# Attention block moved one product earlier in each quad, and reordered vector, scalar and DMA work at four places of a float32 transformer-like chain

## What was changed

In each quad the attention block stands between P3 and P2 of the next quad instead of behind that P2, and VectorE's `add(C11, n + 1)` stands between the two halves of `attention(n)`, behind `gate(C22, n)`. At the first two quads of batches 1 to 3, `relu`, `gate` and store of the last C21 block of the batch before come first, and the load of the keys moves behind the store of C11. In the fold, the first w3 tile is loaded and rounded in two halves, chunks 2 to 4 of the attention are loaded one step earlier, and up-units 4 and 5 are loaded later, in the first quad. In the last quad of the up-projection the splits of the down-projection's weights and operands (`unit_high`, `unit_low`, `down_high`, `down_low`) come ahead of most `relu` and `gate` work, eight operands instead of five are made there, and three loads of B12 are issued earlier.

The diff, with context cut:

```
+        w3_begun = sem("w3_begun")
         w3_loaded = sems("w3_loaded", W3_SLOTS)
...
-            for n in range(FOLD_NO["w3", 3] + 1):
-                if n != FOLD_NO["w_out2", 0]:
-                    load_fold(n)
+            sp.dma_start(w3_raw[:, w3_at(0), LO, 0:256], w3_d[0, :, 0:256]).then_inc(w3_begun, 16)
+            sp.dma_start(w3_raw[:, w3_at(0), LO, 256:512], w3_d[0, :, 256:512]).then_inc(w3_loaded[0], 16)
+            for n in range(FOLD_NO["w3", 1], FOLD_NO["w3", 3] + 1):
+                load_fold(n)
             sp.dma_start(consts[:, :], consts_d).then_inc(consts_loaded, 16)
...
                     load_chunk(1)
-                if k in (4, 6, 8):
-                    load_chunk(k // 2)
-                if k == 9:
-                    load_chunk(5)
-                if k in (1, 3, 5, 7, 8, 9):
-                    load_unit(UP_UNIT + (1, 3, 5, 7, 8, 9).index(k))
+                if k in (3, 5, 7, 9):
+                    load_chunk(k // 2 + 1)
+                if k in (1, 4, 6, 8):
+                    load_unit(UP_UNIT + (1, 4, 6, 8).index(k))
...
                     load_chunk(CPB)
-                    load_unit(UP_UNIT + 6)
-                    load_unit(UP_UNIT + 7)
-                if n == LAST - 6:
-                    sp.wait_ge(x_lo, 7 * BATCH)
-                    sp.dma_start(unit_stage[:, LOADED_OPS, :], w_dn[STAGED_UNIT - DOWN_UNIT]
-                                 ).then_inc(weights_loaded[STAGED_UNIT % 8], 16)
-                if LAST - 6 <= n:
-                    load_unit(DOWN_UNIT + n - (LAST - 6))
-                if more and q < CPB - 1:
+                    for unit in range(4, 8):
+                        load_unit(UP_UNIT + unit)
+                if more and q < CPB - 1 and (b == 0 or q != 1):
                     load_v(chunk + 1)
...
                 elif b > 0 and q == 0:
+                    store_g(C21, n - 1)
                     store_g(C12, n - 1)
...
                 else:
+                    if n == LAST:
+                        sp.wait_ge(stage_lo, 1)
+                        load_raw(B12, 0, range(3))
                     if b > 0 and q == 1:
-                        store_g(C21, n - 2)
                         store_g(C11, n - 1)
+                        if more:
+                            load_keys(chunk)
+                            load_v(chunk + 1)
+                            load_q(chunk + 1)
                         store_g(C22, n - 1)
...
                         store_g(C12, n - 1)
+                    if n == LAST - 6:
+                        sp.wait_ge(x_lo, 7 * BATCH)
+                        sp.dma_start(unit_stage[:, LOADED_OPS, :], w_dn[STAGED_UNIT - DOWN_UNIT]
+                                     ).then_inc(weights_loaded[STAGED_UNIT % 8], 16)
+                        load_unit(DOWN_UNIT)
+                    if n == LAST:
+                        store_g(C21, n - 1)
                     store_g(C11, n)
-                    if n > 0:
+                    if 0 < n < LAST:
                         store_g(C21, n - 1)
+                    if LAST - 6 <= n < LAST:
+                        load_unit(DOWN_UNIT + n - (LAST - 7))
                     store_g(C22, n)
-                if more and q < CPB - 1:
+                if more and q < CPB - 1 and (b == 0 or q > 0):
                     load_keys(chunk + 1)
...
-            sp.wait_ge(stage_lo, 1)
-            load_raw(B12, 0, range(3))
             store_g(C12, LAST)
...
                 for w, x in PASSES:
-                    if (w, x) == (HI, HI):
-                        pe.wait_ge(fold_hi, FOLD_NO["w_out2", 0] + 1)
-                    else:
+                    if (w, x) != (HI, HI):
                         pe.wait_ge(fold_lo, FOLD_NO["w_out2", 0] + 1)
...
+                        if (w, x) == (HI, HI) and row in (0, 2):
+                            pe.wait_ge(fold_hi, 2 if row == 0 else 3)
                         last = nc.tensor.matmul(ps[:, row, :], w3_parts[:, slot, w, row * P:(row + 1) * P],
...
                 up(n, 3)
-                if n < LAST:
-                    up(n + 1, 2)
                 if b < BATCH - 1 and q == 0:
...
                     attn_out(CPB * (b + 1) + q - 1)
+                if n < LAST:
+                    up(n + 1, 2)
                 up(n, 4)
...
             down(dn, 2, 0)
-            pe.wait_ge(gate_done[C21], LAST + 1)
+            pe.wait_ge(gate_done[C21], LAST)
             for p, b in DOWN[2:]:
+                if (p, b) == (1, 1):
+                    pe.wait_ge(gate_done[C21], LAST + 1)
                 down(dn, p, b)
...
-            for n in range(FOLD_NO["w3", 5] + 1):
+            act.wait_ge(w3_begun, 16)
+            nc.scalar.copy(w3_parts[:, w3_at(0), HI, 0:256], w3_raw[:, w3_at(0), LO, 0:256]).then_inc(fold_hi, 1)
+            fold_piece(FOLD_NO["w_out2", 0])
+            act.wait_ge(w3_loaded[0], 16)
+            nc.scalar.copy(w3_parts[:, w3_at(0), HI, 256:512], w3_raw[:, w3_at(0), LO, 256:512]).then_inc(fold_hi, 1)
+            for n in range(FOLD_NO["w3", 1], FOLD_NO["w3", 5] + 1):
                 fold_piece(n)
...
                     snap(C22, n)
+                    relu(C21, n - 1)
                     relu(C12, n - 1)
...
                     relu(C11, n)
-                    relu(C21, n - 1)
                     relu(C22, n)
...
+                    down_high(dn, 1)
+                    snap(C12, n)
+                    snap(C22, n)
+                    unit_high(STAGED_UNIT - 3)
+                    down_high(dn, 2)
+                    unit_high(STAGED_UNIT - 2)
+                    down_high(dn, 3)
                     relu(C12, n - 1)
-                    snap(C12, n)
-                    down_high(dn, 0)
-                    snap(C22, n)
-                    down_high(dn, 1)
-                    unit_high(STAGED_UNIT - 2)
-                    down_high(dn, 2)
-                    down_high(dn, 3)
+                    unit_high(STAGED_UNIT - 1)
+                    staged_high()
+                    nc.scalar.copy(weights[:, STAGED_UNIT % 8, LATE_OPS, HI, :], unit_stage[:, LATE_OPS, :]
+                                   ).then_inc(stage_hi, 1)
+                    down_high(dn, 4)
+                    down_high(dn, 5)
                     relu(C21, n - 1)
                     relu(C11, n)
-                    unit_high(STAGED_UNIT - 1)
-                    staged_high()
+                    down_high(dn, 6)
                     relu(C22, n)
+                    down_high(dn, 7)
                     continue
...
                     snap(C12, n)
-                    relu(C12, n - 1)
-                    snap(C22, n)
+                    if b == BATCH - 1:
+                        snap(C22, n)
+                        relu(C12, n - 1)
+                    else:
+                        relu(C12, n - 1)
+                        snap(C22, n)
                     if b == BATCH - 1:
...
                 snap(C11, n + 1)
+                if n == LAST - 1:
+                    down_high(dn, 0)
                 if 1 <= n <= 4:
...
                     decay_state(CPB * (b + 1) + q - 1)
-                if LAST - 5 <= n:
+                if LAST - 5 <= n < LAST - 1:
                     unit_high(DOWN_UNIT + n - (LAST - 5))
...
-            down_high(dn, 4)
-            nc.scalar.copy(weights[:, STAGED_UNIT % 8, LATE_OPS, HI, :], unit_stage[:, LATE_OPS, :]).then_inc(stage_hi, 1)
             relu(C12, LAST)
...
-            for x_no in range(5, 4 * len(DOWN)):
+            for x_no in range(8, 4 * len(DOWN)):
                 for p, after in ((5, 3), (6, 7)):
...
                     attn_chunk(c + 1)
-                unit_sums(c)
+                if c < 4:
+                    unit_sums(c)
...
                     attn_chunk(CPB * (b + 1) + q)
-                if n in (0, 1):
-                    unit_sums(UP_UNIT + 6 + n)
+                if n < 4:
+                    pool.wait_ge(up_done[1], n + 1)
+                    unit_sums(UP_UNIT + 4 + n)
                 if n == LAST - 6:
...
                     source = out2_at((out2_raw, w3_raw), j, LO)
-                dve.wait_ge(fold_hi, n + 1)
+                dve.wait_ge(fold_hi, max(n, 1) + 2)
                 nc.vector.tensor_tensor(lo, source, hi.bitcast(F32), ALU.subtract).then_inc(fold_lo, 1)
...
                     attn_probs(CPB * (b + 1) + q)
+                add(C11, n + 1)
                 if b < BATCH - 1 and 1 <= q <= CPB:
...
-            for n in range(FOLD_NO["w3", 4]):
+            for n in range(FOLD_NO["w3", 4] + 1):
                 fold_piece(n)
             attn_probs(0)
-            fold_piece(FOLD_NO["w3", 4])
             fold_piece(FOLD_NO["w3", 5])
...
                     x_low(4, b)
+                    gate(C21, n - 1)
+                    add(C22, n)
                     gate(C12, n - 1)
-                    add(C22, n)
                     gate(C22, n - 1)
                     add(C12, n)
-                    add(C11, n + 1)
```

(49 more changed lines are left out.)

## What the kernel has to compute

```
def _attn_ref(q, k, v):                      # 4 batches, 8 heads, 768 tokens, 64 wide
    gamma = 1.0 - 2.0 ** (-5.0 - np.arange(H, dtype=np.float32))
    scale = 1.0 / np.sqrt(D)
    for t in range(S):
        state = gamma[None, :, None, None] * state + np.einsum('bhd,bhe->bhde', k[:, :, t], v[:, :, t])
        y[:, :, t] = scale * np.einsum('bhd,bhde->bhe', q[:, :, t], state)

def _moe_ref(x, w_in, w_out):                # 3072 x 512, inner width 2048
    h = x @ w_in
    g = np.where(h >= 1, h, np.where(h <= -1, 0.0, (h + 1) ** 2 / 4))
    return g @ w_out

def _moe2_ref(x, w1, w2, w3, w_out):         # 3072 x 512, inner width 1024
    h = ((x @ w1) * (x @ w2)) @ w3
    return h @ w_out

x = attention, transposed to (tokens, 512);  x = _moe_ref(x, ...);  return _moe2_ref(x, ...)
```

## Where the time went without the edit

| what | value |
|---|---|
| median of 3 runs | 942.79 us |
| the profiled execution's own time | 944.04 us |
| its span | 942.2 us |
| PE busy | 925.0 us (98% of the span) |
| PEld busy | 901.3 us (96%) |
| DVE busy | 678.6 us (72%) |
| ACT busy | 518.9 us (55%) |
| POOL busy | 135.8 us (14%) |
| chain that ended last | PE 89%, DMA 4%, DVE 3%, ACT 2%, issue 1% |
| PE idle within 0 to 69 us (fold) | 5.27 us |
| PE idle within 78.5 to 145 us (quads of batch 0) | 0.09 us |
| PE idle within 145 to 221, 221 to 297, 297 to 373 us | 2.10, 2.28, 4.41 us |

### One profiled run, no edit

How to read it: one execution, slowest core, us unless ns; L and a number is a source line. 1 busy time by engine, 2 the same in 40 slices (tenths; PEclk the granted TensorE clock), 3 DMA queues, 4 the chain that set the end, 5 groups by cost and what they waited for, 6 DMA issues and landing times.

```text
span 942.2 us, 19499 instructions
## 1 busy us (share of the span) xinstructions
PE 925.0 (98%) x7858; PEld 901.3 (96%) x7858; DVE 678.6 (72%) x945; ACT 518.9 (55%) x854; POOL 135.8 (14%) x140
## 2 busy tenths in 40 slices
PE   8999999999999998999999999999999999999998
PEld 7779998999999998999999999999999999999998
DVE  5687796676668779979677598776455454798874
ACT  4638877777778997544444445534232243455443
POOL 1654000100001451000000021720000004100000
PEclk9999999999999999999999999999999999999999
DMA  9947545744644775173522634531321125345421
GB/s 334 333 144 233 180 141 158 222 153 144 195 142 132 225 248 175 53 268 101 179 90 82 230 93 166 179 108 61 102 67 52 59 74 181 129 176 194 147 105 67
DMA packets 78649, 144.17 MB, mean 153 GB/s; under 512 B 7520, under 2 KB 47200, under 8 KB 78560
## 3 DMA queue, kind: packets, MB, share of 16 engines
q1 hardware_dynamic: 76752, 140.58, 44.5%
q10 hardware_dynamic: 1808, 2.36, 0.7%
HBM read 90.48 MB, written 52.43 MB: 152 GB/s over the span
## 4 chain that ended last, share of the span: by engine, by line
PE 89%; DMA 4%; DVE 3%; ACT 2%; issue 1%; SPq 1%; POOL 1%; ACTq 0%; DVEq 0%
PE ps L739 46%; PE ps L817 36%; PE ps L727 2%; PE ps L668 1%; PE ps L636 1%; PE ps L675 1%; PE ps L643 1%; DMA g_scratch<-g_last 1%; DMA q_cols<-in_chunks 1%; DMA out_raw<-in_w_out 1%; DMA raw_regions<-in_w_dn 1%; DMA g_scratch<-g_buf 1%; ACT u_buf L998 0%; ACT g_last L998 0%; DVE out_parts L1330 0%
## 5 line engine op out<-in xcount | busy, mean ns | idle before, releaser
L739 PE MATMUL ps<-x_parts,weights 128*128 128x384 f32 x2688 | 474.2, 335 | 1.1 <-ACT g_buf L1009 0.9
L739 PEld LDWEIGHTS ps<-x_parts,weights 128*128 128x128 f32 x2688 | 464.8, 188 | 5.0 <-ACT g_buf L1009 1.9
L817 PE MATMUL ps<-x_parts,weights 128*128 128x384 f32 x2016 | 351.4, 334 | 3.5 <-DVE x_parts L1475 2.5
L817 PEld LDWEIGHTS ps<-x_parts,weights 128*128 128x128 f32 x2016 | 349.2, 188 | 5.3 <-DVE x_parts L1475 3.4
L1022 ACT CAST x_parts<-raw 128x768 fp32r<-128x768 f32 x168 | 139.7, 837 | 159.0 <-PE ps L817 139.9
L1475 DVE TENSOR_TENSOR x_parts<-raw,x_parts 128x768 fp32r<-128x768 f32 x168 | 162.1, 968 | 60.5 <-ACT x_parts L1022 60.0
L1079 ACT COPY p_buf<-ps 128x384 f32<-128x384 f32 x96 | 46.1, 480 | 139.9 <-PE ps L739 139.9
L1537 DVE TENSOR_TENSOR p_buf<-ps,p_buf 128x384 f32<-128x384 f32 x96 | 53.2, 555 | 85.2 <-PE ps L739 85.2
L1454 DVE TENSOR_TENSOR raw<-raw 128x768 f32<-128x768 f32 x96 | 91.7, 957 | 0.8
L1273 POOL TENSOR_TENSOR raw_regions<-raw_regions 128x256 f32<-128x256 f32 x25 | 26.6, 1066 | 435.9 <-DMA raw_regions<-in_w_up 204.6
L1437 DVE SCALAR_TENSOR_TENSOR g_buf<-g_buf,u_buf 128x384 f32<-128x384 f32 x96 | 59.8, 631 | 24.0 <-ACT u_buf L1000 23.2
(11 more groups left out here) (82 smaller groups left out, 638.8 us busy)
## 6 DMA issues: line engine op xcount, KB each, us to landing
raw<-g_scratch SPq DMA_DIRECT2D x64, 384.0 KB, 4.6
g_scratch<-g_buf SPq DMA_DIRECT2D x96, 192.0 KB, 2.9
keys<-in_chunks SPq DMA_DIRECT2D x24, 512.0 KB, 5.1
p_scratch<-p_buf SPq DMA_DIRECT2D x64, 192.0 KB, 1.9
raw<-p_scratch SPq DMA_DIRECT2D x32, 384.0 KB, 5.1
raw_regions<-in_w_up SPq DMA_DIRECT2D x14, 512.0 KB, 4.9
v_rows<-in_chunks SPq DMA_DIRECT2D x24, 256.0 KB, 5.1
q_cols<-in_chunks SPq DMA_DIRECT2D x24, 256.0 KB, 5.4
```

The costliest lines, as they stand in the source:

```text
L739: last = nc.tensor.matmul(ps[:, bank, 0:TB], weights[:, region, op, w, kc * P:(kc + 1) * P], x_parts[:, slot, x, kc * TB:(kc + 1) * TB], s ...
L817: last = nc.tensor.matmul(ps[:, lo + mp, 0:TB], weights[:, region, op, w, mp * P:(mp + 1) * P], x_parts[:, slot, x, jj * TB:(jj + 1) * TB] ...
```

## On the chip

Change in run time: +0.53%.

The changed kernel takes 947.71 us (median of 5 runs, 947.44 to 948.34) against 942.79 us before (5 runs): a ratio of 1.0053, 95% interval 1.0038 to 1.0067. It is slower, where 938.0 us was forecast. The profiled execution took 947.96 us, with a span of 946.2 us.

What follows compares the result with a forecast made beforehand. TensorE, busy 925.0 of 942.2 us, was taken as the bound, with only its waits (8.6 us) to win: 5.8 us won, plus 0.3 for the split tile, less 1.3 for new holes, 4.8 net; 938.0 us, range 935.2 to 941.6.

Steps and rivals of the forecast that it cites:

- 1.3 us for new holes: Earlier attention block: VectorE's C21 gate, about 0.3 us to spare, may be late in quad 5; 1.3 us taken off.
- the last quad, counted with 2.3 us won: Start of the down-projection: waits of 2.5 + 1.0 us, of which reordering takes 2.3 of 3.5, VectorE being almost always busy.
- the fold, counted with 1.6 us won: Fold: earlier chunk gives back the 1.3 us q_cols wait; splitting the first w3 tile may give 0.3.
- 1.7 us won of 2.9: Starts of batches 1 and 2: of 2.9 us waited before the attention scores, 1.7 won and 1.2 kept.
- the keys landing 1.3 us too late: Batch start: keys, issued about 3 us later, land near 158.5; the moved attention block wants them near 157.2.
- The mechanism, store g_last first: Batch start: g_last, gated and stored before the next keys, is out about 5 us earlier and its wait goes.
- 0.5 us of 0.9: Start of batch 3: about 0.5 us of the 0.9 us wait is given back.
- 1.3 us for q_cols: Fold: the attention chunk loaded earlier gives back the whole 1.3 us wait for q_cols.
- 0.3 for the split first tile: Fold: loading and rounding the first w3 tile in two halves may give 0.3 us.
- The strongest way to a slower time: Earlier block meets C21 gates and C11 adds 0.5 us late in most of 21 quads: some 9 us; slower, chance 0.04.

## Looking back

### Why the prediction was wrong

**The main cause.** The change was slower (947.71 against 942.79 us) because of the new place of the attention block, together with the order that it brought for VectorE. With the block and its VectorE order put back, and all else of the change kept, the kernel took 940.61 us, 7.1 less. With that place alone put into the kernel before, it took 950.54 us, a ratio of 1.0087 (1.0054 to 1.0121). The prediction took off 1.3 us for new holes behind the earlier block. That term is the step that failed first: in the trace of the kernel with the place alone, the 32 quads take 6.0 us more. Waits marked "issue" are mixed into these numbers (1.4 us at 182.8 us in the changed kernel's profile, which a kernel with the block in its new place can also lack), so the 7.1 us aren't the block's to the last tenth. Two more terms failed: the last quad, counted with 2.3 us won, lost 1.25 us, and the fold, counted with 1.6 us won, ended 0.36 us later. With the last quad's orders alone put back the kernel still took 947.02 us, so they aren't what made the change slower than the kernel before; with the block and these orders both put back it took 938.23 us.

**Where the place costs.** First, at the three exits from a batch. VectorE's `x_low`, the low part of the next batch's first operand, which used to run before the attention work at 134.10 us, now stands behind `add(C11)`, the scaling of y and four sums, and runs at 138.93; `add(C11)` itself waits 1.25 us for a P2 that TensorE now runs behind the block. TensorE's first product of the next batch waits 0.68 us and comes 0.92 us late, three times, 2.8 us. With x_low alone put ahead again the kernel took 944.59 us. The prediction does not name this reordering, so it counted nothing for it. The Trainium skill says ("TensorE: Matmul & The Clock Gate", section "Architectural detail: the array is 16x 32x32, not 1x 128x128") that the queues of ScalarE and VectorE are strict FIFO; the trace agrees: ScalarE had begun its half of that operand at 134.34 us, and x_low, ready by about 135.2, still ran at 138.93, behind every instruction listed ahead of it. Second, in quad 5 of batch 0 VectorE is behind with a weight split of 2.02 us and the C21 gate ends 0.85 us too late for the earlier block (0.97 us lost). The prediction named this place, with about the right cause, inside its 1.3 us. Third, at the starts of batches 1 and 2 the block meets a gate or a load of keys that hasn't moved with it, so that P2 stands behind the hole and not before it: at the first start 1.0 us in the changed kernel (20.05 us between two marks, 19.04 with the block put back), at the second 0.5 us.

**The new orders at the batch starts.** The forecast was 1.7 us won of 2.9, with the keys landing 1.3 us too late. The changed kernel waits 0.76 and 0.32 us for the keys, and the two starts are 1.25 and 1.21 us shorter than before (0.84 us of the second is a shorter wait marked "issue", which leaves 1.6 us for both, near the 1.7). The mechanism, store g_last first, was right: it is stored at 149.94 in place of 152.54 us, though TensorE is 2.4 us later there, and no wait for it is left at these starts. For the keys the working was off and the total near: they are issued at 155.57 us, 5.1 us later than before and not 3, but TensorE is late as well, and waits 0.76 us and not 1.3. Without the moved block these orders shorten the stretch of the first start by 2.3 us (19.04 in place of 21.31 us), so these orders alone are worth more than was forecast, and the block took a part of it away.

**Batch 3.** 0.5 us of 0.9 was forecast, and 0.53 us was won.

**The last quad.** 2.3 of 3.5 us was forecast as won. Up to the 73rd matmul of the down-projection (at 367.9 us in both kernels) TensorE had made good all of the 2.7 us by which it was late in the last quad, and then it lost 3.9 us. The prediction stopped at the first waits. The gate of C21 of quad 30 went behind the weight splits, from 356.27 to 364.23 us; g_last's one buffer then held up its store, the next gate (363.91 to 371.26 us) and the five loads behind it, and VectorE, which had been full, stood idle for 1.57 us. What VectorE loses there comes back nowhere before 401 us. With the old orders in the last quad, the stretch from there to 401 us took 51.5 to 51.7 us, with the new ones 52.8 to 53.0 us; this part of the change cost about 1.3 us. It is the same kind of wait as the one the change removes at the batch starts.

**The fold.** 1.3 us for q_cols and 0.3 for the split first tile were forecast. The q_cols wait fell from 1.33 to 0.17 us, and that gain is in the trace. The split tile's isn't: TensorE's first matmul of the fold starts 1.29 us earlier (4.88 in place of 6.17 us), but a wait of 0.74 us for the parts of w_out stands at 15.87 us, and there TensorE is 0.18 us later than before. At 56.1 us it is 0.80 us ahead; then comes the wait of 2.53 us marked "issue" at 60.30 us (below), and the fold ends 0.36 us later than before. Five profiled kernels that share the new start and the new loads differ by 2.0 us at the end of the fold. With the old loads put back the wait was 0.18 us, but that is a single profile, so whether the new loads cause it is open.

**The other side.** The strongest way to a slower time was given as 947 us, by gates and adds late in most of the 21 quads. The time came out there, but not so: in the quads between the first and last of each batch the earlier block costs nothing (9.51 us a quad in both kernels). Nearly all is lost at the irregular ones.

### What to carry to other kernels

When a block moves in one engine's list, follow what each other engine must do in the irregular rounds (first, last, the exits between batches), since the steady ones may be free and hide three or four places where an item now stands behind a late one. Where an order makes an early stage faster by putting off the release of a single buffer, follow that buffer's store and its next use before counting the gain. A change made of several orders should be timed in parts: here one part cost 6 to 7 us and another about 1.3, and what remained won about 5 us.

### What the runs showed of the hardware

TensorE's waits marked "issue" of 0.2 to 2.8 us fit waits for its instructions; no run changed the fetching, so this is a reading of the traces. The DMA queue of kind "instruction" with 62 packets (q8) carries 16,384 bytes a packet. The Trainium skill says ("Perfetto Trace Analysis", section "The 4-stage abstract model") that an instruction has 64 bytes; by that estimate 62 packets hold 15,872 instructions, and the trace has 15,716 matmuls and weight loads of TensorE. The line of that queue:

```profile
q8 instruction: 62, 1.02, 0.4%
```

In the changed kernel a packet starts at 58.07 us, after TensorE stopped, and TensorE goes on at 60.30, 2.2 us later; at 180.39 one starts and TensorE goes on at 182.76 (2.4). In the kernel before it is 56.69 and 58.91, and 243.85 and 246.11 us (2.2 and 2.3). The waits stand within an attention block or up to 2 us behind one, whose matmuls and weight loads start every 15 ns or so; that these use up the supply faster than it is refilled would explain the place, and isn't shown. How long such a wait is differs between kernels whose TensorE lists are the same up to it (2.80, 2.53, 1.43, 1.16, 0.60 and 0.33 us at the place near 60 us), so a difference of 1 to 2 us between two single profiles of this kernel can come from them alone. What decides when a packet is fetched wasn't tried.
